# Up projection through a precomputed product W_o·W_in, with u and the mixed values kept feature-first

## The edit

- `W_f = W_o @ w_in` (256 x 1024) is made on the chip: 4 blocks of 128 x 512, each of 4 matmuls on float32 operands (`fuse`), between the eighth and the ninth projection of b = 0. ScalarE and VectorE split it (`fused_high`, `fused_low`) into `wfH`, `wfL`. The operands are a transposed `W_o` (laid out so by the host, 0.5 MB) and the raw `w_in` (2 loads of 1 MB), issued by SyncE behind the loads of the last pair of heads. The eight strips of `w_in` and their splits go.
- `up_v(n)` is y @ W_f: 6 matmuls of 512 columns per token tile. `up_u(i)` makes u with features on partitions: 8 blocks of 128 features x 384 tokens per batch element, 6 matmuls of 384 columns each.
- `mix_tokens(i)` has the values stationary and `w_sg` moving: 8 blocks of 128 features x 384 tokens, 18 matmuls of 384 columns each. The result is gated in that layout; `g_ln`, now one number per partition, multiplies the mixed value, and `b_sg` is a row spread over partitions. No transpose of x2 or of the gated values is left.
- `down(n)` accumulates y @ W_o and gated @ w_out in one bank: 18 matmuls of 512 columns; ScalarE copies the sum out (`store_tile`). `mix` and `X2` go.
- Order: both batch elements' experts come first, then on every engine: values of b = 0, u, mixing, values of b = 1 (TensorE's `up_v`), the six `down` of b = 0, u and mixing of b = 1, `down` of b = 1. V has four buffers, the gated blocks three.

The diff, cut to its core:

```diff
-PROJ_BANKS = ((0, 1, 2, 3, 0, 1, 2, 3, 4, 5, 6, 7, 4, 5), tuple(4 + n % 4 for n in range(14)))
-EARLY_PROJ = (4, 2)
+PROJ_BANKS = (0, 1, 2, 3, 0, 1, 2, 3, 4, 5, 6, 7, 4, 5)
+EARLY_PROJ = (4, 0)
...
+FUSED_AT = 8
...
+V_BUFS = 4
+G_BUFS = 3
...
-        yH, yL = eqH, eqL
+        yH, yL = (yH0, yH1), (yL0, yL1)
...
+            sp.dma_start(woT[:, :, :], w_oT.rearrange("p (k n) -> p k n", k=KT)).then_inc(w_o_in, 16)
+            load_w_in(0)
+            load_w_in(1)
...
-            for n in range(O_STEPS + IN_STEPS):
+            for n in range(O_STEPS):
                 split_late(n)
...
+            for n in range(T):
+                inverse_root(n)
             for n in range(OUT_STEPS):
-                split_late(O_STEPS + IN_STEPS + SG_STEPS + n)
-                if n < T:
...
+            for n in range(T, B * T):
...
+            def fused_high(i):
+                k, nh = i % EK, i // EK
+                act.wait_ge(s_["fused"], i + 1)
+                nc.scalar.activation(wfH[:, k, nh * HF:(nh + 1) * HF], banks[:, FUSED_BANK + i, :], ACT.Copy).then_inc(s_["fused_high"], 1)
...
+            def gelu_v(n):
+                wait("up_v", n + 1)
+                wait("v_low", n - V_BUFS + 1)
+                nc.scalar.activation(V[n % V_BUFS][:, :], banks[:, V_BANK + n % 2, :], ACT.Gelu_apprx_tanh).then_inc(s_["gelu_v"], 1)
+            def gelu_u(i):
+                b, h, f = i // BLOCKS_B, i % BLOCKS_B // FT, i % FT
+                wait("up_u", i + 1)
+                wait("gated", BLOCKS_B * b)
+                nc.scalar.activation(uT[:, f, h * HALF:(h + 1) * HALF], banks[:, U_BANK + i % 2, 0:HALF], ACT.Gelu_apprx_tanh)\
+                    .then_inc(s_["gelu_u"], 1)
...
+            def store_tile(n):
+                wait("down", n + 1)
+                if n >= 2:
+                    act.wait_ge(stored[n % 2], 16 * (n // 2))
+                nc.scalar.activation(O[n % 2][:, :], banks[:, DOWN_BANK + n % 2, :], ACT.Copy).then_inc(s_["o_ready"], 1)
+            def values_of(b):
+                for t in range(T + 2):
+                    if t < T:
+                        gelu_v(T * b + t)
+                    if t >= 2:
+                        v_high(T * b + t - 2)
+            values_of(0)
+            for i in range(BLOCKS_B):
+                gelu_u(i)
+            for i in range(BLOCKS_B):
+                g_high(i)
+            values_of(1)
+            for n in range(T):
+                store_tile(n)
+            for i in range(BLOCKS_B, 2 * BLOCKS_B):
+                gelu_u(i)
+            for i in range(BLOCKS_B, 2 * BLOCKS_B):
+                g_high(i)
+            for n in range(T, B * T):
+                store_tile(n)
...
+            def fused_low(i):
...
+            def value_stats(n):
...
+            def normalise(n):
+                m = n % V_BUFS
+                wait("rstd_ready", n + 1)
+                nc.vector.tensor_scalar(V[m][:, :], V[m][:, :], mv[:, m, 0:1], rstd[:, m:m + 1], ALU.subtract, ALU.mult)\
+                    .then_inc(s_["normed"], 1)
...
+            def values_of(b):
+                for t in range(T + 2):
+                    if t < T:
+                        value_stats(T * b + t)
+                    if 1 <= t <= T:
+                        normalise(T * b + t - 1)
+                    if t >= 2:
+                        v_low(T * b + t - 2)
...
+                nc.vector.scalar_tensor_tensor(g[:, :], banks[:, MIX_BANK + i % 2, 0:HALF], g_col[:, f:f + 1], b_row[:, at],
+                                               ALU.mult, ALU.add).then_inc(s_["gate_sum"], 1)
+                wait("gate_sum", i + 1)
+                nc.vector.tensor_tensor(g[:, :], g[:, :], uT[:, f, at], ALU.mult).then_inc(s_["gated"], 1)
...
+            def gate_of(b):
+                for i in range(BLOCKS_B):
+                    gate_block(BLOCKS_B * b + i)
+                    if i:
+                        g_low(BLOCKS_B * b + i - 1)
+                g_low(BLOCKS_B * (b + 1) - 1)
+            values_of(0)
...
+            gate_of(0)
+            values_of(1)
+            gate_of(1)
...
+            def fuse(first_, end):
+                for m in range(first_, end):
+                    i, kt = divmod(m, KT)
+                    k, nh = i % EK, i // EK
+                    if m == 0:
+                        pe.wait_ge(w_o_in, 16)
+                        wait("turned_in_act", GROUPS * PAIRS)
+                        wait("turned_in_dve", GROUPS * PAIRS)
+                        wait("x_copied", KT)
...
+                    last = nc.tensor.matmul(banks[:, FUSED_BANK + i, :], woT[:, kt, k * P:(k + 1) * P], w_inS[:, kt, nh * HF:(nh + 1) * HF],
+                                            start=(kt == 0), stop=(kt == KT - 1))
...
+            def up_v(n):
+                b, t = divmod(n, T)
+                if t == 0:
+                    wait("y_low", 2 * DUOS * (b + 1))
+                if n == 0:
+                    wait("fused_low", FUSED)
+                wait("gelu_v", n - 1)
...
+            def up_u(i):
+                b, h, f = i // BLOCKS_B, i % BLOCKS_B // FT, i % FT
+                wait("gelu_u", i - 1)
+                three(banks[:, U_BANK + i % 2, 0:HALF], pairs_of(wfH, wfL, slice(f * P, (f + 1) * P)),
+                      pairs_of(yH[b], yL[b], slice(h * HALF, (h + 1) * HALF))).then_inc(s_["up_u"], 1)
+            def mix_tokens(i):
...
+                wait("gate_sum", i - 1)
...
+                    for n, (a, x) in enumerate(((vnH, high[:, k, at]), (vnH, w_sgL[:, s, at]), (vnL, high[:, k, at]))):
+                        last = nc.tensor.matmul(banks[:, MIX_BANK + i % 2, 0:HALF], a[:, s, c], x, start=(s == 0 and n == 0),
...
+            def down(n):
...
+                wait("g_low", BLOCKS_B * b + FT * (t // G3 + 1))
+                wait("o_ready", n - 1)
...
+                three(banks[:, DOWN_BANK + n % 2, :], pairs_of(yH[b], yL[b], c) + pairs_of(gH, gL, c),
+                      [(wbH[:, w[kt]], wbL[:, w[kt]]) for kt in range(EK)] + pairs_of(w_outH, w_outL, slice(None))).then_inc(s_["down"], 1)
...
+                    if b == 0 and n == FUSED_AT:
+                        fuse(0, FUSED * KT)
...
+                weigh_duo(b, 1, True)
+            for n in range(T):
+                up_v(n)
+            for i in range(BLOCKS_B):
+                up_u(i)
+            for i in range(BLOCKS_B):
+                mix_tokens(i)
+            for n in range(T, B * T):
+                up_v(n)
+            for n in range(T):
+                down(n)
+            for i in range(BLOCKS_B, 2 * BLOCKS_B):
+                up_u(i)
+            for i in range(BLOCKS_B, 2 * BLOCKS_B):
+                mix_tokens(i)
+            for n in range(T, B * T):
+                down(n)
```

More of the change, by code:

```diff
@@ L52 @@
 O_STEPS = EK * DM // W_STEP
-IN_STEPS = KT * FF // W_STEP
 SG_STEPS = T * S // W_STEP
@@ L523, in y_high @@
                 at = slice(h * HALF, (h + 1) * HALF)
[L524 to L531, removed]
+                nc.scalar.activation(yH[b][:, duo, at], yF[:, at], ACT.Copy).then_inc(s_["y_high"], 1)
             for b in range(B):
                 for n in range(EARLY_PROJ[b], PROJ):
+                    if b == 0 and n == FUSED_AT:
+                        for i in range(FUSED):
+                            fused_high(i)
                     take_projection(b, n)
@@ L550, in _ @@
                         y_high(b, 0, n - 2 * T - 2)
[L551 to L563, removed]
@@ L933, in weigh_pair @@
                 last.then_inc(s_["weighed"], 1)
-            def turn_x2(n):
-                if n % T >= 4:
-                    wait("x2_low", n - 1)
-                elif n % T >= 2:
-                    wait("g_low", n - n % T)
-                else:
-                    wait("gelu_v", n - n % T)
-                for kt in range(KT):
-                    last = nc.tensor.transpose(banks[:, x2_bank(n), kt * P:(kt + 1) * P], X2[:, n // T, n % T, kt * P:(kt + 1) * P],
-                                               ident[:, :])
-                last.then_inc(s_["x2_turned"], 1)
             def project(b, n):
                 kind, j, g = PROJ_ORDER[n]
-                bank = PROJ_BANKS[b][n]
-                earlier = [m for m in range(n) if PROJ_BANKS[b][m] == bank]
+                bank = PROJ_BANKS[n]
+                earlier = [m for m in range(n) if PROJ_BANKS[m] == bank]
                 if earlier:
@@ L1053, in parts @@
-            def parts(high, low, at):
-                return [(high[(slice(None), kt, at)], low[(slice(None), kt, at)]) for kt in range(KT)]
-            def up_v(n):
-                wait("w_in_split", 2 * IN_STEPS)
-                wait("x2_low", n + 1)
-                if n == 1:
-                    wait("x2_ready", B * T)
-                wait("gelu_v", n - 1)
-                three(banks[:, 2 + n % 2, :], parts(x2H[n % 2], x2L[n % 2], slice(None)), parts(w_inH, w_inL, slice(HF, FF)))\
-                    .then_inc(s_["up_v"], 1)
```

(18 more changed lines are left out.)

324 lines of the change are left out of this document (121 added, 203 removed).

## The computation

```python
h = x @ w_in                      # 512 x 1024, then gelu (tanh form)
u, v = (h[..., :d_ff // 2], h[..., d_ff // 2:])
v_n = (v - mu) / np.sqrt(var + 1e-06) * g_ln
v_s = np.einsum('ts,bsd->btd', w_sg, v_n) + b_sg[None, :, None]
gated = u * v_s
return (x + gated @ w_out)        # w_out 512 x 512
```

## Where the time went without the edit

| | us |
|---|---|
| runs | 432.44, 432.55, 433.46 |
| median | 432.55 |
| span of the profiled execution | 438.3 |
| TensorE busy with matmuls | 403.8 (92%) |
| VectorE busy | 217.8 (50%) |
| ScalarE busy | 187.6 (43%) |
| GpSimd busy | 168.9 (39%) |

### One profiled run, no edit

One profiled execution on the slowest core, in us unless ns is written; L12 is line 12 of the kernel. 1 busy time (PEld: TensorE's weight loads), 2 busy tenths in 40 slices (PEclk: granted clock), 3 DMA queues, 4 the chain that ended last, 5 costly groups with the idle time before them and its releaser, 6 DMA issues.

```text
span 438.3 us, 7364 instructions
## 1 busy us (share of the span) xinstructions
PE 403.8 (92%) x2728; PEld 321.8 (73%) x2728; DVE 217.8 (50%) x598; ACT 187.6 (43%) x500; POOL 168.9 (39%) x206
## 2 busy tenths in 40 slices
PE   3679989899899989899998879999999999999996
PEld 1446656566679978689997768788888888888885
DVE  1452466644234796621788753376333335643232
ACT  3562567665325694634776642424111113421010
POOL 5498599999987345100000854441000001010000
PEclk9985999999999999999999999999999999999999
DMA  6421344423113200000000213100000010000101
GB/s 213 140 95 49 97 137 142 127 66 93 49 57 105 79 1 1 1 1 1 1 0 2 76 50 93 47 2 0 1 24 25 24 72 1 1 2 0 48 26 73
DMA packets 11508, 22.22 MB, mean 51 GB/s; under 512 B 1360, under 2 KB 4432, under 8 KB 11472
## 3 DMA queue, kind: packets, MB, share of 16 engines
q1 hardware_dynamic: 11472, 21.74, 15.6%
HBM read 18.59 MB, written 3.15 MB: 50 GB/s over the span
## 4 chain that ended last, share of the span: by engine, by line
PE 64%; POOL 22%; DVE 5%; issue 5%; ACT 1%; DMA 1%; SPq 0%; DVEq 0%; POOLq 0%; ACTq 0%
POOL Pa L353 19%; PE banks L862 13%; PE banks L863 13%; PE banks L864 13%; PE banks L1147 11%; PE banks L1030 4%; PE banks L1006 2%; PE banks L990 2%; DVE Pb L690 2%; POOL wbL L343 1%; PE banks L882 1%; POOL wbH L340 1%; PE banks L945 1%; PE banks L1167 1%; DVE PTE L700 1%
## 5 line engine op out<-in xcount | busy, mean ns | idle before, releaser
L353 POOL TENSOR_SCALAR Pa<-Pa,RIa 128x260 f32<-128x260 f32 (+1 forms) x96 | 82.6, 888 | 14.7 <-DVE RIa L630 14.7
L606 DVE CUSTOM_DVE_ANT_0 Pa<-banks,win 128x260 f32<-128x260 f32 (+1 forms) x96 | 33.3, 403 | 51.2 <-PE banks L882 51.2
L437 ACT ACTIVATE Pa<-Pa,NMa 128x260 f32<-128x260 f32 (+1 forms) x96 | 46.1, 483 | 16.0 <-DVE NMa L606 16.0
L417 POOL TENSOR_TENSOR rstd<-vare,minus_half 128x1 f32<-128x1 f32 x12 | 6.6, 553 | 98.2 <-DVE vare L823 98.2
L882 PE MATMUL banks<-kd,qd 64*128 64x260 f32 (+1 forms) x192 | 31.1, 451 | 10.9 <-DVE NMa L606 6.0
L862 PE MATMUL banks<-w_inH,x2H 128*128 128x512 f32 x96 | 38.8, 404 | 0.7 <-ACT X L563 0.7
L863 PE MATMUL banks<-w_inL,x2H 128*128 128x512 f32 x96 | 37.9, 395 | 0.0
L864 PE MATMUL banks<-w_inH,x2L 128*128 128x512 f32 x96 | 37.9, 395 | 0.0
L1006 PE MATMUL banks<-ident,Pb 128*128 128x128 f32 x168 | 28.7, 283 | 9.0 <-DVE PTE L700 3.5
L387 POOL TENSOR_TENSOR X<-RI,gate_w 128x768 f32<-128x768 f32 x4 | 5.9, 1477 | 79.2 <-DVE RI L711 79.2
L584 ACT ACTIVATE gH<-banks 128x512 fp32r<-128x512 f32 x12 | 7.2, 599 | 68.2 <-PE banks L1167 68.2
(11 more groups left out here) (146 smaller groups left out, 986.6 us busy)
## 6 DMA issues: line engine op xcount, KB each, us to landing
kd<-in_kT SPq DMA_DIRECT2D x8, 396.0 KB, 3.1
qd<-in_qT SPq DMA_DIRECT2D x8, 384.0 KB, 3.7
va<-in_v SPq DMA_DIRECT2D x8, 384.0 KB, 3.4
out<-O SPq DMA_DIRECT2D x12, 256.0 KB, 2.0
raw<-in_w_sgT SPq DMA_DIRECT2D x9, 256.0 KB, 2.7
raw<-in_w_in SPq DMA_DIRECT2D x8, 256.0 KB, 2.7
raw<-in_w_b SPq DMA_DIRECT2D x8, 193.0 KB, 3.3
vs<-in_vsink SPq DMA_DIRECT2D x8, 144.0 KB, 3.6
```

Of the source, the lines that this page charges most:

```text
L353: nc.gpsimd.tensor_scalar(Pa[s][:, h, t, a:WIN], Pa[s][:, h, t, a:WIN], RIa[:, s, h, t:t + 1], None, ALU.mult)\
L437: nc.scalar.activation(Pa[s][:, h, t, a:WIN], Pa[s][:, h, t, a:WIN], ACT.Exp, bias=NMa[:, s, h, t:t + 1], scale=-1.0, accum_out=RSa[:, s, ...
L606: nc.vector.tensor_tensor_reduce(out=Pa[s][:, h, t, a:WIN], in0=banks[:, 2 * (t % 2) + h, 0:WIN - a], in1=m[:, :], scale=-SCALE, scalar=3. ...
```

## Forecast, written ahead of the run

TensorE's matmul throughput was taken as the bound. Its work changes (−29.2), the new wait (+7.1) and the lower clock (+2.2) gave −19.9 of span, −19.6 of time: 413.0 us, range 405 to 421.

## Measured

Faster: a run takes 5.7% less time than it did.

The kernel after takes 408.47 us (median of four runs, 408.01 to 408.79); four runs of the kernel before beside it take 433.0 (432.44 to 433.58). The ratio is 0.9431, with a 95% interval from 0.9415 to 0.9447: 24.5 us less. In a second comparison the kernel after took 408.81 (ratio 0.9411, 0.934 to 0.9483). The forecast was 413.0, with 405 to 421 as its range.

What follows compares the result with a forecast made beforehand.

Steps and rivals of the forecast that it cites:

- The new wait: Values of b = 0: VectorE sets the pace and TensorE stands behind `gelu_u(0)`; +7.1 us, bounds 5 and 9.
- in time for the first inverse root: Values of b = 0: GpSimd's strips of w_sg end 4.1 us behind the last weighing, early enough not to delay normalising.
- The clock: After the wait in values of b = 0, TensorE comes back at its lower clock level; 2.2 us lost, ends 0 and 6.9.
- The near end: Lower clock after the wait lasts 4.4 us, as read from early score products; 2.2 us lost.
- The far end: Lower clock after the wait lasts 13.8 us, as in an early stretch of the trace; 6.9 us lost.
- The third rival: Lower clock stays through u and mixing of b = 0, losing 31.6 us in place of 2.2: 442 us; chance 0.05.
- W_f: Between projections of b = 0: 16 float32 matmuls at 0.93 us, nothing hiding them; +14.9 us, ends 7.5 and 17.
- float32 is cheap: Rival on the product W_f: each float32 matmul costs 0.47 us, 7.4 us less in all, 405.7 us; chance 0.12.
- the weighing pair: Paired 128-column float32 matmuls on disjoint array halves, 0.233 us a pair; scaled by columns to 0.93 per W_f matmul.
- 216 `down` products at 0.234: Expected sign in the trace: the `down` products of both batch elements run at the 512-column price read from the mix.
- The savings of v, u and transposes: TensorE in the experts: −16.9 us for up projection of v, −16.9 for u, −10.5 for dropped transposes.
- Level, 0 taken: At `down(2)` of b = 0: cover of 16.8 us against 16.6 needed, so no wait charged, up to 3 if it slips.

Runs made afterwards that it cites:

- e3: Kernel after, with twenty unused float32r matmuls put between the second and third u block of b = 0, where TensorE would stand: 406.58 us, ratio 0.9381.
- e0: The kernel before, unchanged, profiled once more: 433.25 us, span 431.5.
- e2: Kernel after with half of W_f's contraction left out, 8 float32 matmuls in place of 16 (wrong results, time only): 402.68 us, ratio 0.9281.
- e4: Kernel after with the residual y @ W_o left out of `down`, 72 products fewer: 396.2 us, ratio 0.9129.

## Review

### Why the prediction was right, and where it missed

**The new wait.** Right in place and cause; in size it was too large: 4.92 + 0.63 us of standing against 6.3 + 0.8. The first product behind the wait starts 16.4 us behind the last weighing (278.85 − 262.45), where the forecast had 17.6. Nearly all of the 1.2 us is the price of a round of a value tile, taken four times: it is 2.07 us, not 2.31. VectorE's timeline of one:

```profile
272.79 0.69 DVE L840 BATCH_NORM_STATS2 bn<-V 128x6 f32<-128x512 f32 x1
...
273.73 0.15 DVE L842 TENSOR_SCALAR vare<-mv 128x1 f32<-128x1 f32 x1
273.80 0.54 DVE L847 TENSOR_SCALAR V<-V,mv,rstd 128x512 f32<-128x512 f32 x1
274.25 0.68 DVE L852 TENSOR_TENSOR vnL<-V,vnH 128x512 fp32r<-128x512 f32 x1
274.85 0.69 DVE L840 BATCH_NORM_STATS2 bn<-V 128x6 f32<-128x512 f32 x1
```

Normalising to low part is 0.45 from start to start, where 0.58 was taken from the earlier trace rows, and the statistics are 1.01 up to the next start, where 1.12 was taken. One step did not hold: "in time for the first inverse root". GpSimd's strips ended 5.2 us behind the last weighing, not 4.1, and the inverse root started at 267.63, half a microsecond after the statistics of the first tile. But VectorE was busy with the statistics of the second tile meanwhile:

```profile
267.98 0.15 DVE L842 TENSOR_SCALAR vare<-mv 128x1 f32<-128x1 f32 x1
268.20 0.55 DVE L847 TENSOR_SCALAR V<-V,mv,rstd 128x512 f32<-128x512 f32 x1
```

Where nothing delays it, a normalising starts 0.07 behind the start of that last step of the statistics (273.73 to 273.80), so the late strips cost at most 0.15 us. The first normalising came 5.75 us behind the weighing, where the forecast had 3.6 + 1.12 + 1.12 = 5.84. By the stage table the phase took 24.9 us where the forecast had 26.1.

**The clock.** 2.0 us in the trace, where 2.2 was taken; e3 gives back 2.0 in the trace and 1.9 in time. The near end had been read from durations alone, in the earlier trace rows: the profile has the granted clock there, from 18 to 23 us, as 1.00, though products took twice as long. Even so the 4.4 us fit: behind the wait u products cost 0.32 up to 283.2, for 4.3 us. The far end, 13.8 us at the lower level, came from the stretch of the earlier trace rows, which e0 does not have. The Trainium skill (TensorE: Matmul & The Clock Gate, HAM oscillation) says that pauses make TensorE start again at half rate; this trace agrees, with 0.50 behind the wait and 1.00 five microseconds on. The third rival (a level that stays low through the mixing) is refuted: the mixing runs 144 products in 25.15 us.

**W_f.** On the path whole, as said; its size was 0.858 × 16 = 13.7, not 14.9. The rival "float32 is cheap" (0.47) falls by the 0.858 of this trace and of e2. Scaling the weighing pair by its columns overstated the price by 8%. That the two of such a pair run side by side fits it, but no run timed one of them alone, so this stays argued. The Trainium skill (FP8 and Floating Point Precision, TensorE Precision Notes) has four passes for true float32. Worked out from it, an estimate is 0.94 by the price of 0.2342, and 0.92 by the 0.2295 of a 512-column product measured behind; the trace has 0.858, 3.7 float32r products, and so is much nearer to four passes than to two.

**The products removed.** u at 0.1747, `down` and `up_v` at about 0.2295. The term "216 `down` products at 0.234" missed: 0.2342 had been read from the mix. The last two stages came out 2.0 us shorter than forecast. Of this 216 × 0.0047 = 1.0 is `down` and 36 × 0.0047 = 0.2 `up_v`; 336 products of u and mixing at 0.1747 in place of 0.1756 are 0.3; and the end, from the start of the last matmul (403.45) to the end of the span, is 3.55 us in place of 3.8. About 0.3 is left over. The savings of v, u and transposes were not undone one by one; they are read from the stage table and not shown separately.

**The mix and b = 1.** Moving the mix into `down` cost what it saved (−8.4 in its stage). "Level, 0 taken" at `down(2)` held, with a margin of 1.5 us, shown by e4.

**The sum.** −19.9 forecast, −24.5 measured: W_f −1.2, values phase −1.2, the last two stages −2.0, and −0.2 in the experts. All four terms missed to the same side, so none made up for another; the gain forecast was a fifth too small. The factor 0.987 from span to time came from the stretch at the lower clock in that one profile; without it the forecast would have been 412.7, so it cost nothing. The stretch could have: a forecast made as an absolute span would have carried the 6.8 us along.

### What to carry to other kernels

When a change takes matmuls away from a phase, count anew what the thinner phase still hides, and look at what stands behind the last item in each in-order queue: here most of the new cost was the place of `gelu_u(0)` in ScalarE's program, and moving it gained 6.1 us. Price a wait of TensorE with the clock it loses afterwards. Before trusting a single pause of several microseconds, look at TensorE's granted clock in that stretch, and take a second profile of the kernel before or compare span and run. And a late helper costs nothing while the engine that waits for it has other work: look at what that engine did in the gap.

### What was not expected of the hardware

- In one execution of the kernel before TensorE ran at a granted 0.51 for 13.8 us, busy for 13.77 of them, and GpSimd stood for 5.98 us behind it; in the next the same stretch ran at 1.00 and the pause was 0.38. What made the clock fall stays open.
- A float32 product of 512 columns over the full array costs 0.858 us, 3.7 times a float32r one at 0.2295.
- 512-column float32r products cost 0.2342 us in the mix of the kernel before, 0.2297 in its token mixing and 0.2295 in `down` of the kernel after, each dense and at full clock. Why stays open.
- VectorE's instructions overlap: one of 0.54 us is followed by a start 0.45 later, so a sum of durations overstates a round.
